# The last batch's router rows in another buffer, its w2 pieces asked for one by one, and the order of the first expert transfers

**Trace summary.** How to read it: one execution, slowest core, us unless ns; L and a number is a source line. 1 busy time by engine, 2 the same in 40 slices (tenths; PEclk the granted TensorE clock), 3 DMA queues, 4 the chain that set the end, 5 groups by cost and what they waited for, 6 DMA issues and landing times.

```text
span 1222.3 us, 23724 instructions
## 1 busy us (share of the span) xinstructions
PE 1122.4 (92%) x7457; PEld 1031.1 (84%) x7458; DVE 770.4 (63%) x1457; ACT 568.3 (46%) x1044; POOL 548.0 (45%) x601
## 2 busy tenths in 40 slices
PE   6999999999999999999788999999608999799997
PEld 5999999999999999999678998989606788577785
DVE  3888888888888888888533272626344523452532
ACT  4666666666666666666242323324204411432411
POOL 6777777777777777775110010010243510440400
PEclk9999999999999999999879999999858999899998
DMA  5545443344544334443410103010326521541110
GB/s 185 143 144 154 147 136 107 93 141 144 154 145 140 104 94 141 144 115 96 138 39 1 39 19 129 0 39 1 108 83 219 185 86 34 196 133 44 34 38 27
DMA packets 68110, 125.94 MB, mean 103 GB/s; under 512 B 8238, under 2 KB 19630, under 8 KB 68080
## 3 DMA queue, kind: packets, MB, share of 16 engines
q1 hardware_dynamic: 38720, 53.01, 14.1%
q10 hardware_dynamic: 23376, 52.59, 13.8%
q0 software_dynamic: 5984, 19.95, 4.7%
HBM read 69.25 MB, written 57.33 MB: 104 GB/s over the span
## 4 chain that ended last, share of the span: by engine, by line
PE 38%; DVE 5%; issue 2%; DMA 2%; ACT 2%; POOL 1%; DVEq 0%; SPq 0%; POOLq 0%; ACTq 0%
PE second_ps L1585 10%; PE first_ps L1577 8%; PE wide L905 7%; PE tall L905 5%; PE tall L974 2%; PE small L974 2%; PE ht_ps L1569 1%; DMA rows_in<-sorted_tokens 1%; PE xt_ps L1562 1%; DMA sorted_tokens<-y,slot 1%; DVE w_l L1714 1%; DVE spatial_l L1254 1%; POOL sorted_tokens L868 1%; DVE val L1250 1%; ACT spatial_h L1122 1%
## 5 line engine op out<-in xcount | busy, mean ns | idle before, releaser
L639 DVE TENSOR_SCALAR_CACHE_REDUCE probs<-scores 128x1152 f32<-128x1152 f32 x144 | 195.4, 1357 | 62.4 <-PE scores L484 61.4
L484 PE MATMUL scores<-k_t,q_t 128*128 128x384 f32 x960 | 202.6, 348 | 1.3 <-DVE probs L639 1.3
L583 ACT ACTIVATE probs<-probs,neg_max 128x1152 f32<-128x1152 f32 x144 | 181.7, 1262 | 0.0
L614 ACT CAST pt_h<-ring 128x384 fp32r<-128x384 f32 x288 | 138.5, 481 | 74.0 <-PE ring L491 68.1
L507 PE MATMUL acc<-pt_h,v_parts 128*128 128x256 f32 (+1 forms) x576 | 169.1, 316 | 0.6 <-DVE pt_l L705 0.6
L491 PE MATMUL ring<-consts,probs 128*128 128x128 f32 x1296 | 165.4, 273 | 0.7 <-DVE pt_l L705 0.7
L484 PEld LDWEIGHTS scores<-k_t,q_t 128*128 128x128 f32 x960 | 161.5, 189 | 2.2 <-DVE probs L639 2.1
L507 PE MATMUL acc<-pt_l,v_parts 128*128 128x256 f32 (+1 forms) x576 | 157.2, 295 | 0.0
L340 POOL TENSOR_TENSOR pt_l<-mid,pt_h 128x384 fp32r<-128x384 f32 x144 | 145.4, 1010 | 12.0
L491 PEld LDWEIGHTS ring<-consts,probs 128*128 128x128 f32 x1296 | 146.4, 142 | 2.4 <-DVE pt_l L705 1.8
L705 DVE TENSOR_TENSOR pt_l<-ring,pt_h 128x384 fp32r<-128x384 f32 x288 | 145.6, 547 | 0.0
(11 more groups left out here) (212 smaller groups left out, 2551.0 us busy)
## 6 DMA issues: line engine op xcount, KB each, us to landing
sorted_tokens<-pad_row ACTq DMA_DIRECT2D x16, 2570.0 KB, 12.5
x_and_u<-moe_w POOLq DMA_DIRECT2D x10, 1024.0 KB, 6.1
k_nat<-k SPq DMA_DIRECT2D x32, 288.0 KB, 2.8
v_nat<-v SPq DMA_DIRECT2D x32, 288.0 KB, 4.7
q_nat<-q SPq DMA_DIRECT2D x32, 256.0 KB, 2.9
w_raw<-moe_w ACTq DMA_DIRECT2D x3, 2048.0 KB, 10.2
rows_in<-sorted_tokens SPq DMA_DIRECT2D x23, 257.0 KB, 2.7
x_heads<-x_pair SPq DMA_DIRECT2D x16, 256.0 KB, 4.1
```

Source lines behind the costliest of these rows:

```text
L484: mm = nc.tensor.matmul(scores[:, c, 0:CK], q_t[par][:, side, t * P:(t + 1) * P], k_t[par][:, c * CK:(c + 1) * CK], start=(i == 0), stop=( ...
L583: nc.scalar.activation(probs[n % 3][:], probs[n % 3][:], ACT.Exp, bias=neg_max[:, n % 3:n % 3 + 1], scale=-1.0, accum_out=row_sum[:, n:n + ...
L614: nc.scalar.copy(pt_h[:, 3 * c:3 * c + 3, n * P:(n + 1) * P], ring[c][:, 0:CK].rearrange("p (i r) -> p i r", i=3)).then_inc(s["high_done"], 1)
L639: nc.vector.tensor_scalar(probs[n % 3][:], scores[:, :, 0:CK], -0.5 * DH ** -0.5, None, ALU.mult, ALU.min, accum_out=neg_max[:, n % 3:n % ...
```

**Timings so far.**

| | us |
|---|---|
| three runs, median | 1226.3 |
| lowest, highest | 1225.33, 1229.69 |
| the profiled execution | 1224.12 |
| its span, first to last instruction | 1222.3 |
| TensorE busy in it | 1122.4 |

**Computes.**

```python
for s in range(S):
    fresh_e = int(np.argmax(logits[b, s]))
    if s == 0 or local_gate[b, s] < 0.5:
        e = fresh_e
    else:
        e = prev_e if prev_e >= 0 else fresh_e
    prev_e = e
    p = softmax(logits[b, s])
    out[b, s] = p[e] * (relu(x[b, s] @ w1[e]) @ w2[e])
```

**Change tried.** Six things are done, all in the mixer's last batch and the first steps of the experts, but for the third, which holds for every batch.

1. `val`'s memory is made a little larger, and the last batch's `y` is laid there (`y_of`). ScalarE's first copy then waits for `val_lo` and for the end of the rank before, in place of `y_free`.
2. The last rank's rows lie in `gated[0]`, `gated[1]` and `bsp`, since `val` is in use.
3. The codes stay in PSUM, in two halves of 288, one in each `small` bank: `spread` is six matmuls in place of five, the two copies go, and the scan over the codes is two scans of 288, the second started from the first's last element.
4. The four pieces of expert 0's `w2` are requested as memory comes free: two after the last turn of x, one after the first gated product of the last batch, one after the third. ScalarE casts them between its copies of y tiles (two after tile 1, one after tile 2, one after tile 3), and VectorE subtracts, ahead of `choose`; GpSimd's four subtractions go.
5. SyncE waits for the scatters in `load_rows`, after it has read its entries.
6. GpSimd requests expert 1's `w2` after the first sorted rows have landed, not after the scatters.

```diff
-        sp.wait_ge(s["gated_ready"], KD * B)
+        sp.wait_ge(s["x_turned"], QT * B)
         for piece in range(PIECES):
             part = slice(2 * piece, 2 * piece + 2)
+            if piece == 2:
+                sp.wait_ge(s["gated_ready"], KD * (B - 1) + 1)
+            elif piece == 3:
+                sp.wait_ge(s["gated_ready"], KD * (B - 1) + 3)
             sp.dma_start(w2_raw[:, part], ...)
...
-        for piece in range(PIECES):
-            part = slice(2 * piece, 2 * piece + 2)
-            pool.wait_ge(s["w2_hi"], piece + 1)
-            nc.gpsimd.tensor_tensor(w2_l[:, part], w2_raw[:, part], ...)
         scatter(B - 1)
...
-        def project(b):
+        def project(b, last=False):
             for t in range(QT):
                 act.wait_ge(s["y_done"], QT * b + t + 1)
-                if t == 0:
+                if t == 0 and last:
+                    act.wait_ge(s["val_lo"], B)
+                    act.wait_ge(s["scan_step"], RANK * b + 1)
+                elif t == 0:
                     act.wait_ge(s["y_free"], b + 1)
-                nc.scalar.copy(y[:, t, 0:YA], tall[t % 2][:, 0:YA])
+                nc.scalar.copy(y_of(b)[:, t, 0:YA], tall[t % 2][:, 0:YA])
...
+                if last and 1 <= t < QT - 1:
+                    first_high(((), (4, 5), (6,), (7,))[t])
...
-            nc.vector.tensor_copy(codes[:, 0:MAIN], small[1][0:E, 0:MAIN])
-            then(nc.vector.tensor_copy(codes[:, MAIN:T], small[0][0:E, 0:REM]))
-            then(nc.vector.tensor_scalar(keeps, codes, 0.0, None, ALU.is_equal))
-            then(nc.vector.tensor_tensor_scan(chain, keeps, codes, 0.0, ALU.mult, ALU.add))
+            then(nc.vector.tensor_scalar(halved(keeps), codes, 0.0, None, ALU.is_equal))
+            then(nc.vector.tensor_tensor_scan(chain[:, 0:HT], keeps[:, 0:HT], codes[:, 0], 0.0, ALU.mult, ALU.add))
+            then(nc.vector.tensor_tensor_scan(chain[:, HT:T], keeps[:, HT:T], codes[:, 1], chain[:, HT - 1:HT],
+                                              ALU.mult, ALU.add))
...
+        for piece in range(PIECES):
+            part = slice(2 * piece, 2 * piece + 2)
+            dve.wait_ge(s["w2_hi"], piece + 1)
+            nc.vector.tensor_tensor(w2_l[:, part], w2_raw[:, part], ...)
         choose(B - 1)
...
             sp.wait_ge(s["x_turned"], g + 1)
+            sp.wait_ge(s["scattered"], 16 * QT * B)
             sp.dma_start(rows_in[:], sorted_dram[bass.ds(row, P)])
...
         sp.wait_ge(s["counts_ready"], 1)
-        sp.wait_ge(s["scattered"], 16 * QT * B)
         places(sp, place)
...
         pool.wait_ge(s["counts_ready"], 1)
-        pool.wait_ge(s["scattered"], 16 * QT * B)
+        pool.wait_ge(s["rows_loaded"], 16)
```

More of the change, by code:

```diff
@@ L751, in mixer_and_routing @@
     wout_raw = u_t[:, :, 0:DM]
-    val = sb("val", [P, QT, FH])
+    val_space = sb("val", [P, QT * YW])
+    val = val_space[:, 0:QT * FH].rearrange("p (t n) -> p t n", t=QT)
     val_h, val_l = (shared["spatial_" + part][:, QT * T:].rearrange("p (t n) -> p t n", t=QT) for part in "hl")
@@ L761, in mixer_and_routing @@
     gate_l = sb("gate_l", [P, KD, TP], F32R)
-    y = sb("y", [P, QT, YW])
-    logits = y[:, :, DM:DM + E + 1]
-    wout_t = y[:].rearrange("p t c -> p (t c)")[:, 0:KD * DM].rearrange("p (k n) -> p k n", k=KD)
+    y_space = sb("y", [P, QT, YW])
+    y_last = val_space[:].rearrange("p (t c) -> p t c", t=QT)
+    wout_t = y_space[:].rearrange("p t c -> p (t c)")[:, 0:KD * DM].rearrange("p (k n) -> p k n", k=KD)
     top = sb("top", [P, QT])
@@ L777, in mixer_and_routing, with y_of, scan_rows @@
     chosen = sb("chosen", [P, QT, E])
-    scan_rows = val[0:E].rearrange("p t n -> p (t n)")
-    codes, keeps, chain, ranks = (scan_rows[:, i * T:(i + 1) * T] for i in range(4))
+    def y_of(b):
+        return y_last if isinstance(b, int) and b == B - 1 else y_space
+    def scan_rows(b):
+        if isinstance(b, int) and b == B - 1:
+            return gated[0][0:E], gated[1][0:E], bsp[0:E]
+        return tuple(val_space[0:E, i * T:(i + 1) * T] for i in range(3))
     onehot = sb("onehot", [E, T])
@@ L789, in mixer_and_routing @@
     at_place = sb("at_place", [E, LIST])
-    small = [pb(f"small{i}", [P, 512]) for i in range(2)]
+    smalls = pb("smalls", [P, 2, 512])
+    small = [smalls[:, i] for i in range(2)]
+    codes = smalls[0:E, :, 0:HT]
     wide = [pb(f"wide{i}", [P, 2, 512]) for i in range(2)]
@@ L870, in scatter @@
                     out_offset=bass.IndirectOffsetOnAxis(ap=slot[0:rows, t:t + 1], axis=0),
-                    in_=y[0:rows, t, 0:ROW], in_offset=None).then_inc(s["scattered"], 16)
+                    in_=y_of(b)[0:rows, t, 0:ROW], in_offset=None).then_inc(s["scattered"], 16)
         with pool.Fori(0, B - 1) as b:
@@ L876, in pool_program @@
             pool.sem_inc(s["y_free"], 1)
-        for piece in range(PIECES):
-            part = slice(2 * piece, 2 * piece + 2)
-            pool.wait_ge(s["w2_hi"], piece + 1)
-            nc.gpsimd.tensor_tensor(w2_l[:, part], w2_raw[:, part], w2_h[:, part].bitcast(F32), ALU.subtract
-                                    ).then_inc(s["w2_lo"], 1)
         scatter(B - 1)
@@ L1019, in spread @@
             for t in range(QT):
-                rows = rows_of(t)
-                out = small[1][0:E, t * P:t * P + rows] if t < QT - 1 else small[0][0:E, 0:rows]
-                mm = nc.tensor.matmul(out, code8[:, t], ident[:, 0:rows], start=True, stop=True)
+                for half in range(2):
+                    a, e = max(t * P, half * HT), min(t * P + rows_of(t), (half + 1) * HT)
+                    if a < e:
+                        mm = nc.tensor.matmul(codes[:, half, a - half * HT:e - half * HT], code8[:, t],
+                                              ident[:, a - t * P:e - t * P], start=True, stop=True)
             mm.then_inc(s["spread_done"], 1)
@@ L1134, in spatial @@
                 nc.scalar.copy(gate_h[:, m, 0:T], gated[m % 2][:]).then_inc(s["gate_hi"], 1)
-        def project(b):
+        def project(b, last=False):
             for t in range(QT):
                 act.wait_ge(s["y_done"], QT * b + t + 1)
-                if t == 0:
+                if t == 0 and last:
+                    act.wait_ge(s["val_lo"], B)
+                    act.wait_ge(s["scan_step"], RANK * b + 1)
+                elif t == 0:
                     act.wait_ge(s["y_free"], b + 1)
-                nc.scalar.copy(y[:, t, 0:YA], tall[t % 2][:, 0:YA])
-                nc.scalar.copy(y[:, t, YA:YW], small[t % 2][:, 0:YA]).then_inc(s["y_ready"], 1)
+                nc.scalar.copy(y_of(b)[:, t, 0:YA], tall[t % 2][:, 0:YA])
+                nc.scalar.copy(y_of(b)[:, t, YA:YW], small[t % 2][:, 0:YA]).then_inc(s["y_ready"], 1)
+                if last and 1 <= t < QT - 1:
+                    first_high(((), (4, 5), (6,), (7,))[t])
         def soften(b):
@@ L1200, in scalar_program @@
         batch(B - 2, False)
-        project(B - 1)
+        project(B - 1, True)
         soften(B - 1)
-        first_high(range(PIECES, 2 * PIECES))
     def vector_program(dve):
@@ L1277, in then @@
                 dve.wait_ge(s["route_step"], n[0])
+            logits = y_of(b)[:, :, DM:DM + E + 1]
             l8 = logits[:, :, 0:E]
@@ L1314, in rank, with halved @@
             dve.wait_ge(s["spread_done"], b + 1)
-            nc.vector.tensor_copy(codes[:, 0:MAIN], small[1][0:E, 0:MAIN])
-            then(nc.vector.tensor_copy(codes[:, MAIN:T], small[0][0:E, 0:REM]))
-            then(nc.vector.tensor_scalar(keeps, codes, 0.0, None, ALU.is_equal))
-            then(nc.vector.tensor_tensor_scan(chain, keeps, codes, 0.0, ALU.mult, ALU.add))
+            keeps, chain, ranks = scan_rows(b)
+            def halved(row):
+                return row.rearrange("p (h c) -> p h c", h=2)
+            then(nc.vector.tensor_scalar(halved(keeps), codes, 0.0, None, ALU.is_equal))
+            then(nc.vector.tensor_tensor_scan(chain[:, 0:HT], keeps[:, 0:HT], codes[:, 0], 0.0, ALU.mult, ALU.add))
+            then(nc.vector.tensor_tensor_scan(chain[:, HT:T], keeps[:, HT:T], codes[:, 1], chain[:, HT - 1:HT],
+                                              ALU.mult, ALU.add))
             then(nc.vector.tensor_scalar(onehot[:], chain, const("expert1", E), None, ALU.is_equal))
@@ L1334, in tag @@
             nc.vector.tensor_copy(slot[:], out[:, :, E]).then_inc(s["y_tagged"], 1)
-            nc.vector.tensor_copy(y[:, :, DM + 1].bitcast(I32), tokens[:]).then_inc(s["y_tagged"], 1)
+            nc.vector.tensor_copy(y_of(b)[:, :, DM + 1].bitcast(I32), tokens[:]).then_inc(s["y_tagged"], 1)
             dve.wait_ge(s["counted"], 2 * b + 1 + 1)
-            nc.vector.tensor_reduce(y[:, :, DM], chosen[:], AX.X, ALU.add).then_inc(s["y_tagged"], 1)
+            nc.vector.tensor_reduce(y_of(b)[:, :, DM], chosen[:], AX.X, ALU.add).then_inc(s["y_tagged"], 1)
             nc.vector.tensor_scalar(tokens[:], tokens[:], float(T), None, ALU.add).then_inc(s["counted"], 1)
```

(5 more changed lines are left out.)

**Outcome.** Faster: a run takes 1.2% less time than it did.

The changed kernel took 1212.16 us (median of four runs, 1210.91 to 1215.38), the kernel before 1227.99 beside it: 15.8 us less, a ratio of 0.9876, 95% interval 0.9846 to 0.9907. The forecast was 15.5 us less, the range 1204 to 1216. The profiled execution took 1212.04 with a span of 1210.3, 12.0 less than the span before.

A forecast was written before the change was run, and what follows sets the result against it. TensorE was taken as the bound, busy 1122.4 of 1222.3 us, with its deepest hole in the bridge to the first expert tile. 8.95 + 7.0 + 6.45 - 0.2 - 4.5 - 2.2 = 15.5 gives 1210.8 us, range 1204 to 1216.

The forecast's parts named there:

- Y's own memory: Last batch's bridge: without TensorE's stall and the slow tile 2, `choose` starts at 873.1 against 882.03, 8.95 us gained.
- The pieces between the copies: Last batch: w2 casts and subtractions cost nothing, no copy is late, the last subtraction ends 0.8 us before `choose`.
- Rival B: Bridge gain four us smaller, 1215: `choose` waits for the last w2 piece or rows still take 5.67; chance 0.12.
- VectorE alone: Last batch, `choose` to the rank's end, without GpSimd's subtractions: rank ends at 890.24 against 897.24, 7.0 us gained.
- The other batches: Earlier batches: rank shorter by some 0.4 but hidden behind TensorE; an extra matmul in `spread` loses 0.2 us.
- Rival C: All four ranks: PSUM scans are slow; at scans 6.5 times as costly, 23 us lost and 1233.8; chance 0.04.
- The first rows: After the last scatters: rows issued at 908.93 instead of 912.40, landed 911.6 against 918.07, 6.45 us gained.
- with expert 1's w2 not yet on its way: First rows' load: its landing takes 2.7 us; at the upper bound of 5.67, 3 us of gain would go.
- What is late next: First expert tile: expert 1's w1 shares with the moved w2, so TensorE stalls 4.5 us, plus 2.2 for the clock.
- w1 starts to flow at T + 5.1: First expert tile, T the first rows' landing: w1 flows at half rate beside w2 (0.41 MB/us together), landing T + 15.7.
- The clock cost: First expert tile: TensorE's clock may fall after the 4.5 us stall, costing 2.2 us, bounds 0 and 3.
- Rival A: First expert tile: w1 isn't late, so no stall, 22.2 us gained and 1204.1; chance 0.2.

The follow-up runs named there:

- e3_y_waits_again: Changed kernel with only part 1 undone: last batch's y in its own memory, first copy waiting for y_free; 1216.68 us, ratio 0.9919.
- e4_w2_low_on_gpsimd: Changed kernel with expert 0's w2 casts back behind the last soften and the four subtractions back on GpSimd; 1218.14 us, ratio 0.9926.
- e9_codes_in_psum_alone: Kernel before with part 3 alone, codes read from PSUM in two halves without copies; 1225.21 us against 1226.56, ratio 0.9994.
- e1_w2_at_scatter: Changed kernel with only part 6 undone: GpSimd requests expert 1's w2 when the scatters have landed; 1209.71 us, ratio 0.9868.
- e8_w1_first_w2_at_scatter: Changed kernel with expert 1's w1 requested once the first rows landed, ahead of ScalarE's first cast, and w2 at the scatters' landing; 1208.82 us, ratio 0.9853.
- e6_w2_after_w1: Changed kernel with GpSimd requesting expert 1's w2 only when w1 has landed; 1208.87 us, ratio 0.9856.
- e2_w1_first: Changed kernel with ScalarE requesting expert 1's w1 once the first rows have landed, ahead of its first cast; 1206.04 us, ratio 0.9833.
- e5_entries_after_scatter: Changed kernel with only part 5 undone: SyncE waits for the scatters before reading its entries; 1216.05 us, ratio 0.9901.

**Why the prediction was right, point by point.**

**Y's own memory: right.** 8.5 of 8.95. The idle of 6.7 and the slow tile are both gone, and e3_y_waits_again brings back an idle of 3.0 and a slow tile, 4.3 us of the stretch. The forecast charged the wait to the scatters and left open what made them slow; about half was the four w2 pieces. With all but part 1, as e3_y_waits_again has it, the stretch is 17.1 us: 4.3 less than before, so the other 4.3 are what part 1 adds to part 4. Part 1 without part 4 was not run.

**The pieces between the copies: right.** Every w2 cast had its data, no copy was late, and the last subtraction kept 0.75 of the 0.8 us of slack. Rival B has not come.

**VectorE alone: right in size.** 6.9 of 7.0. `keeps` from PSUM took 0.75, forecast 0.77. What GpSimd cost before shows best in the scan over the codes, 1.35 us in the batch before:

```profile
891.04 3.37 DVE L1318 TENSOR_TENSOR_SCAN val<-val 8x576 f32<-8x576 f32 x1
```

e4_w2_low_on_gpsimd puts back 5.3; the remaining 1.6 are part 3's, as e9_codes_in_psum_alone shows on the kernel before (13.6 for the stretch instead of 15.2). I had counted part 3's worth in this batch only as copies saved; while GpSimd works, a scan that reads PSUM also escapes it. That the sum still met 7.0 is because the change does both.

**The other batches: right.** A rank there takes 5.2 us instead of 5.5, all hidden; the 0.2 us for `spread` doesn't show either (the shift of 2.5 us between the profiles is the same before the first `rank` and at w1_l). Rival C, the slow scans, is refuted: two of 0.74 and 0.80 for one of 1.35.

**The first rows: right.** 6.4 of 6.45. But 3 us of it were put down to w2 being out of the way (part 6), and e1_w2_at_scatter shows that part 5 alone gives them: the rows landed in 2.69 with w2 requested at the scatters. The step "with expert 1's w2 not yet on its way" named the wrong part. (That such a load can take under 3 us stands in the earlier trace rows; the earlier trace rows has only a scatter of 2.62.)

**What is late next: right in mechanism, off in its parts.** W1 landed 14.3 us after its issue, forecast 12.5, TensorE idled 5.80, and its restart moved by 6.3 us (from T to the last twelve matmuls of the tile it was 15.4 us before and 21.7 after), forecast 4.5. The part that failed is "w1 starts to flow at T + 5.1": w1's first packet moved at T + 6.3 and a steady stream of them only from T + 7.0, when w2's first half (1.0 MB) was through, the same hold as in e1_w2_at_scatter. The windows 904 to 905 and 905 to 906 of the changed kernel, 2 to 4 us behind w1's issue:

```profile
q0 software_dynamic: 99, 0.41, 102.4%
...
q0 software_dynamic: 85, 0.32, 82.3%
q10 hardware_dynamic: 11, 0.05, 15.2%
```

The rate was also misread. The earlier trace rows has 0.16 MB for each load in that microsecond, 0.33 together and not 0.41; SyncE's queue moved the rest, a line that the rows leave out:

```profile
q1 hardware_dynamic: 41, 0.08, 21.9%
```

0.41 is what two loads share when no third is there, as in 908 to 910 of e8_w1_first_w2_at_scatter (0.81 MB in 2 us), so the sum built on it came to no harm.

The clock cost 2.2 as I took it: the twelve matmuls behind the stall took 5.05 us, 2.84 before. And 1.7 came back that I had not counted: the second tile took 12.35 us instead of 14.04, for the most part since TensorE's wait of 1.4 us in it, for VectorE held up beside GpSimd's subtractions, has gone. It stood here before:

```profile
943.65 0.50 PE L1585 MATMUL second_ps<-spatial_h 128*128 128x512 f32 x1 [1.43 <-DVE spatial_l L1701]
```

GpSimd's first two subtractions now ended at 926.83, when VectorE's last two w1 pieces began, and these took 2.35 us together, not 4.54. 6.3 + 2.2 - 1.7 = 6.8 met 6.7 by two errors that cancel, which is luck. Rival A is refuted by the wait itself; that the wait is due to w2 is shown by e6_w2_after_w1.

The Trainium skill (DMA: Bandwidth & Descriptors, Queues, rings and completion order) has the engines take turns between queues that have work. The traces agree late in the overlap (0.40 and 0.41 MB in 908 to 910 of e8_w1_first_w2_at_scatter), but not at its start, where the earlier request had the engines to itself (0.41 MB in 904 to 905 of the changed kernel, 2 to 3 us behind w1's issue).

The Trainium skill (SBUF — State Buffer, Who interferes with whom) says that a GpSimd instruction that reads SBUF and started first blocks a VectorE instruction that has two SBUF inputs or runs in a two-port mode, and that one with at most one SBUF input outside these modes is free of it. The trace of e9_codes_in_psum_alone agrees: with GpSimd subtracting throughout, `onehot`, from SBUF, took 2.43 us and the scan with one operand in PSUM 0.74. Which mode an instruction ran in no run here shows.

**The sum.** The bridge and the first tiles give 21.8 - 6.8 = 15.0, the forecast was 22.4 - 6.7 = 15.7, and the medians 15.8, or 14.9 when the changed kernel ran again.

**What to carry to other kernels.**

When a transfer is moved to get out of one load's way, ask which load it now meets, and which of the two is waited for first; a request for the urgent one 3 us earlier was worth 5 us here, and parting the change would have shown that its sixth piece costs 1 to 3 us and gives nothing. Cover that has a few tenths of slack (0.46 us in front of the w1 cast) is a price in waiting. Work moved off GpSimd pays on VectorE's path when both read memory at that time.

**What the runs showed of the hardware that I had not expected.**

A load of 2 MB asked for within 4 us of another of 2 MB moved its first packets 2.3 to 4.1 us after its issue, read in windows of 0.25 us from eight profiles; where none was under way it was 1.0 to 1.4. It is whichever asks second: ScalarE's w1 behind w2 (3.1 us in the changed kernel, 3.8 in e1_w2_at_scatter), and GpSimd's w2 behind w1 (4.1 in e2_w1_first). In six of the eight its stream began when what the other engine had asked for before it was through: 1.0 MB of w2 in five of them, 2.0 MB in e1_w2_at_scatter. The other two are e5_entries_after_scatter (0.3 MB of w2, 2.3 us) and e2_w1_first (1.6 of w1's 2.1 MB).

TensorE's clock fell after an idle of only 2.2 us: the twelve matmuls behind it in e8_w1_first_w2_at_scatter took 4.58 us instead of 2.84, at a granted 0.64. An idle of 3.0 us cost 1.8 in the next tile, 3.7 cost 1.5, 5.8 cost 2.2, 6.2 cost 1.9, 6.7 cost 2.3 and 7.1 cost 2.7, so the cost follows the length only loosely. Nor does the length tell whether the clock falls: in front of the second batch TensorE idled 2.87 us in both profiles, and the granted clock in 668 to 672 was 1.00 before and 0.60 after.

A VectorE scan with one operand in PSUM ran at its own speed next to GpSimd (0.74 us for 288), where the scan from memory alone had been slowed from 1.35 us to 3.37 by the same neighbour.
